# Channel mixer of an mLSTM, mixture and mixer chain: two 64-row passes in one slot of the TensorE array, with a ring of four activations

**Profiler page.** How to read it: one execution, slowest core, us unless ns; L and a number is a source line. 1 busy time by engine, 2 the same in 40 slices (tenths; PEclk the granted TensorE clock), 3 DMA queues, 4 the chain that set the end, 5 groups by cost and what they waited for, 6 DMA issues and landing times. The chain is left out here.

```text
span 408.5 us, 6739 instructions
## 1 busy us (share of the span) xinstructions
PE 353.1 (86%) x2464; PEld 313.8 (77%) x2464; DVE 212.6 (52%) x446; ACT 181.3 (44%) x455; POOL 78.6 (19%) x78
## 2 busy tenths in 40 slices
PE   0466698788967899999987798899999999999996
PEld 0345586677956789898876587898999999999996
DVE  8724646787565877768788644363122321132222
ACT  4538446958444776756756633352111111111110
POOL 8225248554000111100053423000000000000000
PEclk9999888999999999999998799999999999999999
DMA  7995969784032412403033211000000100010001
GB/s 229 277 230 159 193 164 255 206 219 133 1 74 81 117 40 47 111 2 77 1 97 94 64 43 55 0 2 2 0 2 0 65 1 0 2 37 30 0 2 64
DMA packets 28560, 32.42 MB, mean 79 GB/s; under 512 B 1904, under 2 KB 23424, under 8 KB 28528
## 3 DMA queue, kind: packets, MB, share of 16 engines
q1 hardware_dynamic: 27328, 28.52, 26.2%
q10 hardware_dynamic: 864, 1.97, 1.5%
q0 software_dynamic: 336, 1.51, 1.4%
HBM read 26.83 MB, written 2.02 MB: 71 GB/s over the span
## 5 line engine op out<-in xcount | busy, mean ns | idle before, releaser
L1234 DVE SCALAR_TENSOR_TENSOR rT_lo<-psB,rT_hi 128x512 fp32r<-128x512 f32 x36 | 24.9, 692 | 96.3 <-ACT rT_hi L881 96.3
L881 ACT ACTIVATE rT_hi<-psB 128x512 fp32r<-128x512 f32 x36 | 21.6, 599 | 102.7 <-PE psB L1245 102.7
L1270 PE MATMUL psS<-qbd,kq 104*128 104x256 f32 x96 | 30.4, 472 | 24.4 <-DMA vone<-in_v 24.4
L1493 PE MATMUL psS<-w_ch_hi,rT_lo 128*128 128x320 f32 x144 | 44.5, 309 | 0.0
L1493 PE MATMUL psS<-w_ch_lo,rT_hi 128*128 128x320 f32 x144 | 44.4, 309 | 0.0
L1270 PEld LDWEIGHTS psS<-qbd,kq 104*128 104x128 f32 x96 | 21.2, 231 | 30.2 <-issue 15.6
L1493 PE MATMUL psS<-w_ch_hi,rT_hi 128*128 128x320 f32 x144 | 44.3, 308 | 0.0
L1245 PE MATMUL psB<-uT_hi,w_ch_hi 128*128 128x512 f32 x108 | 42.4, 393 | 0.0
L1245 PE MATMUL psB<-uT_lo,w_ch_hi 128*128 128x512 f32 x108 | 42.4, 393 | 0.0
L795 ACT ACTIVATE pr<-psS,negmax 128x768 f32<-128x768 f32 (+5 forms) x48 | 30.1, 638 | 15.2 <-issue 8.7
L1245 PE MATMUL psS<-ks,qs 128*128 128x512 f32 (+3 forms) x128 | 30.1, 361 | 0.8 <-ACT logit L765 0.8
(11 more groups left out here) (209 smaller groups left out, 800.0 us busy)
## 6 DMA issues: line engine op xcount, KB each, us to landing
gb<-g_dram SPq DMA_DIRECT2D x12, 512.0 KB, 6.6
kq<-in_k_q SPq DMA_DIRECT2D x24, 160.0 KB
knat<-in_kn SPq DMA_DIRECT2D x12, 256.0 KB
ks<-ks SPq DMA_DIRECT2D x8, 384.0 KB, 5.2
vone<-in_v SPq DMA_DIRECT2D x12, 164.0 KB
qbd<-in_q SPq DMA_DIRECT2D x24, 80.0 KB
sig<-in_og ACTq DMA_DIRECT2D x6, 320.0 KB, 6.0
raw<-in_w_ch SPq DMA_DIRECT2D x6, 320.0 KB, 2.9
```

The costliest lines, as they stand in the source:

```text
L881: nc.scalar.activation(rT[t % RR][0][:, :], ps[:, :], ACT.Relu).then_inc(rT_hi_ok, 1)
L1234: nc.vector.scalar_tensor_tensor(rT[t % RR][1][:, :], ps[:, :], 0.0, as_f32(rT[t % RR][0][:, :]), ALU.max, ALU.subtract).then_inc(free(key ...
L1270: last = nc.tensor.matmul(ps[:, 2 * P * a:2 * P * (a + 1)], kq[t % RA][0:BLK, 0, a, :], qbd[t % RA][0:BLK, a, :, :].rearrange("p two t -> ...
L1493: last = nc.tensor.matmul(ps[:, 512 * (a % 2):512 * (a % 2) + D], lw, rw, start=(m == 0 and j == 0), stop=(m == CM - 1 and j == 2))
```

**Old kernel.**

| what | before |
|---|---|
| time, median of 3 | 405.82 us |
| span of the profiled execution | 408.5 us |
| granted TensorE clock, mean | 0.975 |
| TensorE matmul busy | 353.1 us (86%), 2464 passes |
| VectorE busy | 212.6 us (52%) |
| ScalarE busy | 181.3 us (44%) |
| GpSimd busy | 78.6 us (19%) |
| chain of waits, share of TensorE matmul at line 1245 into psB | 22% |
| chain of waits, share of TensorE matmul at line 1493 into psS | 15% |

**Reference program.**

```python
def _moe2_ref(x, w_tok1, w_tok2, w_ch1, w_ch2):
    xt = x.transpose(0, 2, 1)
    h = np.maximum(xt @ w_tok1, 0.0) @ w_tok2
    u = x + h.transpose(0, 2, 1)
    h2 = np.maximum(u @ w_ch1, 0.0) @ w_ch2
    return (u + h2).astype(np.float32)
```

**Change tried.** Blocks come in pairs in the order of TensorE: two `ch1`, then the two `ch2` of the pair before. The pass with the low activations of the 64-row chunk uses only the 64 rows that hold the high weights. In an even block it comes last and uses rows 0 to 63; in an odd block it comes first and uses rows 64 to 127, so that the two stand next to each other. For that GpSimd leaves the weights' high part on the lower rows for even blocks and on the upper rows for odd ones, with two subtractions of 64 rows and three strips of 128 columns in place of one of 64 rows and 768 columns. The ring `rT` has four entries.

```diff
-        RR = 3
+        RR = 4
...
+        by_parity = []
         for a in range(2):
             for c in range(KC):
+                if c == KC - 1:
+                    by_parity.append(len(pieces))
...
-        for t in range(len(steps) + 2):
+        for t in range(0, len(steps) + 2, 2):
             if t < len(steps):
-                order.append(("ch1",) + steps[t])
+                order += [("ch1",) + steps[t], ("ch1",) + steps[t + 1]]
             if t >= 2:
-                order.append(("ch2",) + steps[t - 2])
+                order += [("ch2",) + steps[t - 2], ("ch2",) + steps[t - 1]]
...
+                if j in by_parity:
+                    def blocks(ap, rows, odd):
+                        return ap[rows, :].rearrange("p (m two n) -> p m two n", two=2, n=P)[:, :, odd, :]
+
+                    low, high = slice(0, HALF), slice(HALF, P)
+                    own = raw[j % RW][:, 0:width(j)]
+                    nc.gpsimd.tensor_tensor(blocks(hi, high, 0), blocks(own, high, 0), as_f32(blocks(hi, high, 0)),
+                                            ALU.subtract).then_inc(w_even_ok, 1)
+                    pool.wait_ge(w_even_ok, by_parity.index(j) + 1)
+                    nc.gpsimd.tensor_tensor(blocks(hi, low, 1), blocks(own, low, 1), as_f32(blocks(hi, low, 1)),
+                                            ALU.subtract).then_inc(w_lo_ok, 1)
+                    pool.wait_ge(w_lo_ok, j + 1)
+                    return
...
-                    products(ps[:, :], model_terms(w_ch1_s, slice(m * P, (m + 1) * P), uT,
-                                                   slice(g * GT, (g + 1) * GT), True)).then_inc(full(key), 1)
+                    mcols, gcols = slice(m * P, (m + 1) * P), slice(g * GT, (g + 1) * GT)
+                    half = slice(HALF * (m % 2), HALF * (m % 2 + 1))
+                    terms = model_terms(w_ch1_s, mcols, uT, gcols, True)[:-1]
+                    rest_of = (w_ch1_s[0][half, KC - 1, mcols], uT[1][half, KC - 1, gcols])
+                    products(ps[:, :], [rest_of] + terms if m % 2 else terms + [rest_of]).then_inc(full(key), 1)
```

More of the change, by code:

```diff
@@ L343, in mlstm_moe_mixer @@
         steps = [(g, m) for g in range(GROUPS) for m in range(CM)]
-        for t in range(len(steps) + 2):
+        assert CM % 2 == 0 and HC % (2 * P) == 0
+        for t in range(0, len(steps) + 2, 2):
             if t < len(steps):
-                order.append(("ch1",) + steps[t])
+                order += [("ch1",) + steps[t], ("ch1",) + steps[t + 1]]
             if t >= 2:
-                order.append(("ch2",) + steps[t - 2])
+                order += [("ch2",) + steps[t - 2], ("ch2",) + steps[t - 1]]
         use, count, turn = {}, {s: 0 for s in slot_names}, {}
@@ L439, in mlstm_moe_mixer @@
         w_lo_ok = sem("w_lo_ok")
+        w_even_ok = sem("w_even_ok")
         xT_hi_ok = sem("xT_hi_ok")
```

**Outcome.** Run time went up by 0.65%.

The changed kernel takes 408.69 us (median of 22 runs, 404.54 to 413.19) beside 406.35 us for the kernel before (median of 22, 402.36 to 417.30). The ratio is 1.0065, with a 95% interval of 1.0039 to 1.0090: slower by 0.65%, or 1.6 to 3.7 us.

What follows compares the result with a forecast made beforehand. TensorE was taken to bound the channel mixer. Complete overlap was worth 4.1 us, less the cost of height changes; the middle, 2.1 us, with GpSimd at zero, gave 403.7 us, range 400.8 to 408.0.

Steps and rivals of the forecast that it cites:

- TensorE alone bounds the mixer: Channel mixer: waits alternate 1.84 us of eight `ch1` passes with 1.75 us of twelve `ch2` passes, nothing between them.
- two passes on different row halves run side by side: Channel mixer, 18 pairs: neighbouring passes may overlap, saving 0.23 us a pair, 4.1 us if complete.
- the price of the change of height: Twice in each mixer pair: changing between full-height and half-height passes costs up to 0.22 us a pair; 2.1 us gain taken.
- the upper bound: Up to 0.22 us for changing: 28 half-width passes took 1.68 us, against 1.46 us at exactly half of 0.104 us.
- the prediction's 0.104 us: Time of each full-width transpose behind the 28 half-width passes, read as 0.73/7.
- the prediction's stretch: 28 half-width passes in the trace, 199.94 to 201.62, taking 1.68 us to the next kind, 0.060 us each.
- The strongest way to slower: Mixer pairs: no overlap and array empty at both changes, 2 x 0.16 us each, 5.8 us, 411.6 us; over 1% slower: 0.13.
- GpSimd's two subtractions: 64-row piece, long before the mixer: one 1.82 us subtraction becomes two, some tenths of a us longer in all; effect zero.

**Why the prediction was wrong.**

The main cause: TensorE pays for each change between 128-row and 64-row passes, and the kernel changes twice in each of 18 pairs. In the trace of the changed kernel the two changes take 0.40 us a pair, while running two 64-row passes in the place of one saves 0.23 us, the distance between two starts. With the passes put back to full height, and the order in pairs, the ring of four and GpSimd's strips all kept, the channel mixer (from the last `u_res` to the first `fin`) took 129.16 us in place of 132.80 us; the kernel before took 129.52 us.

- That TensorE alone bounds the mixer was right. With full-height passes the rest of the change costs nothing; it won 0.36 us.
- That two passes on different row halves run side by side was right, and so was its worth of 18 x 0.23 = 4.1 us. With both passes on the same half instead, the mixer took 4.02 us longer.
- The step that failed is the price of the change of height. The prediction took at most 0.22 us a pair for it, the time that a stretch of 28 half-width passes (64 of 128 columns of the array) in the expert attention took beyond half that of full-width ones, and then the middle between that and nothing, a gain of 2.1 us. Measured are 0.40 us a pair: 18 x (0.40 - 0.23) = 3.1 us lost, and 3.28 us in the trace. Halving the upper bound had no row behind it. Nor was it an upper bound: the stretch began after an idle time, so it holds no wait on the way in, and it ends at the start of the next full-width pass, so it holds no cost of that pass itself. The trace of the kernel before has such a stretch with work on both sides (timeline of TensorE, then of its weight loads):

```profile
245.49 0.38 PE L1426 MATMUL psB<-ident,pwide 128*128 128x128 f32 x2
245.81 1.75 PE L1415 MATMUL psB<-prT,ve_last 128*64 128x128 f32 x28
247.48 0.41 PE L1245 MATMUL psB<-h_hi,w_tok_hi 128*128 128x320 f32 x1
247.74 0.31 PE L1245 MATMUL psB<-h_lo,w_tok_hi 128*128 128x320 f32 x1
247.88 0.31 PE L1245 MATMUL psB<-h_hi,w_tok_lo 128*128 128x320 f32 x1
```

```profile
245.80 1.51 PEld L1415 LDWEIGHTS psB<-prT,ve_last 128*64 128x64 f32 x28 [0.17 <-issue]
247.48 0.19 PEld L1245 LDWEIGHTS psB<-h_hi,w_tok_hi 128*128 128x128 f32 x1 [0.17 <-issue]
```

In these lines the two full-width passes ahead take 0.32 us where two at the prediction's 0.104 us would take 0.21 us, and the first full-width pass behind is followed after 0.26 us, the next one after 0.14 us. That is 0.11 and 0.12 us outside of the 28 passes, which take 1.67 us here, nearly as in the prediction's stretch. With the prediction's own 0.22 us for the inside it makes up to 0.45 us for both changes (an estimate, and for half-width passes), more than the 0.23 us saved: these lines would have pointed to a loss.

- The strongest way to slower was thought to be halves that do not overlap plus an array that runs empty, at 2 x 0.16 us a pair. The halves did overlap. The wait at a change was shorter than that 0.16 us, some 0.10 us each way, but the first pass behind a change costs another 0.10 us: with the 64-row passes issued twice, the starts at the two changes lie 0.31, 0.34, 0.33 and 0.33 us apart, where between full-height passes it is 0.23 us. In the changed kernel the weight load that otherwise starts 0.22 us ahead of its pass starts together with it, and that pass takes 0.50 us instead of 0.39 us. This second part had no term in the prediction. With the 64-row passes placed apart, so that every block changes twice, the mixer took 143.56 us, 0.39 us more for each of its 36 blocks than before. With the 64-row passes issued twice between the same two changes it took only 4.26 us more than the changed kernel, one slot a pair, so the price does belong to the change and not to the passes.
- GpSimd's two subtractions take up to 0.3 us more than the one of 1.82 us, off the path, as predicted.

The Trainium skill, "TensorEngine Tiling (Array Packing)", section "Key Properties", says that changing the tiling mode drains TensorE, whereas changing only the tile does not. The traces agree as far as they go: 0.32 us to the first pass of the other height instead of 0.23 us, and no such wait between lower and upper half (starts 0.01 us apart when the 64-row passes were issued twice). Whether the array is empty at the change they do not show. The Trainium skill, "TensorE: Matmul & The Clock Gate", section "Measured speedup vs the span model", counts a packed group as one pass plus about 4 ns for each further tile. The 0.01 us agrees with that to the two decimals of the timeline, but a sum by it alone would have come out 18 x 0.23 = 4.1 us faster (an estimate); measured was the mixer 3.28 us slower.

**What to carry to other kernels.**

Count the changes of pass height in a stream of matmuls before counting what the packing saves: here each way costs about 0.20 us, nearly a full pass of 512 columns (0.23 us), so one shared slot between two changes loses and a longer run of packed passes would be needed. By these numbers two slots saved for each two changes would about break even (an estimate: 0.46 us against 0.40 us); it was not run as a kernel. When a price is read from a stretch of a trace, look at what stands just before and just behind it: part of the price can fall there.

**What the runs showed of the hardware that was not expected.**

The weight load is held back in both directions: in the changed kernel the first full-height load after the halves also starts with its pass (346.42 us), and that pass takes 0.50 us. Within one height it is not held back even on the same rows. With both 64-row passes on rows 0 to 63 the matmuls and their weight loads stand in the timeline as

```profile
311.78 0.73 PE L1263 MATMUL psB<-uT_lo,w_ch_hi 64*128 64x512 f32 x2
311.78 0.29 PEld L1263 LDWEIGHTS psB<-uT_lo,w_ch_hi 64*128 64x128 f32 x2 [0.35 <-issue]
```

Both loads together take 0.29 us, of which a single one takes 0.18 us, so the second load began some 0.1 us behind the first, while the first pass was still running. A pair took 7.59 us, just one slot of 0.23 us more than side by side.
